# Down product of the experts: high-part products first, relu row turned in halves, one row turn moved behind a down product

**Trace summary.** The page is one execution under the profiler, slowest core; times in us unless marked ns, Lnnn a source line. Parts: engine busy times, 40 slices in busy tenths (PEclk is TensorE's granted clock), DMA queues, the critical chain, the costliest instruction groups (busy, mean ns, idle before and its releaser), DMA issues.

```text
span 1036.3 us, 19975 instructions
## 1 busy us (share of the span) xinstructions
PE 982.6 (95%) x5694; PEld 790.3 (76%) x5695; DVE 515.8 (50%) x1227; ACT 439.5 (42%) x767; POOL 309.5 (30%) x653
## 2 busy tenths in 40 slices
PE   5779999999999999999989799999999999999994
PEld 2557777777787777888768688888888888888883
DVE  2667676765667666766746522243352524422221
ACT  3536456655565546565542412142331423312210
POOL 2754221222222222345661212222221212211210
PEclk9889999999999999999999899999999999999997
DMA  9402322221232311611015711133161511111110
GB/s 341 158 11 82 92 83 92 92 87 54 74 94 93 92 31 42 214 45 44 27 52 183 275 60 41 45 127 122 41 205 49 192 51 41 49 42 41 41 45 25
DMA packets 64760, 92.63 MB, mean 89 GB/s; under 512 B 42944, under 2 KB 45120, under 8 KB 64704
## 3 DMA queue, kind: packets, MB, share of 16 engines
q1 hardware_dynamic: 55584, 61.96, 18.7%
q0 software_dynamic: 9120, 29.97, 8.4%
HBM read 70.37 MB, written 21.54 MB: 89 GB/s over the span
## 4 chain that ended last, share of the span: by engine, by line
PE 89%; POOL 3%; DVE 2%; issue 2%; ACT 2%; DMA 1%; SPq 0%; POOLq 0%; ACTq 0%; DVEq 0%
PE ps L1447 40%; PE ps L1540 19%; PE ps L1454 9%; PE ps L1512 7%; PE ps L1521 3%; PE ps L1483 3%; PE ps L1561 2%; PE ps L1422 2%; PE ps L1440 2%; PE ps L1402 2%; POOL w_scaled L466 1%; PE ps L1411 1%; POOL w_sum L468 1%; DMA qb<-y_sorted 1%; POOL w_in L453 0%
## 5 line engine op out<-in xcount | busy, mean ns | idle before, releaser
L1540 PE MATMUL ps<-w_out,zr 128*128 128x512 f32 x864 | 226.1, 406 | 2.5 <-ACT w_out L654 2.5
L1447 PE MATMUL ps<-W,zr 128*128 (+1 forms) x912 | 221.1, 399 | 2.6 <-DVE zr L1206 2.6
L1447 PE MATMUL ps<-W,xr 128*128 (+1 forms) x912 | 219.3, 396 | 2.8 <-POOL small L604 2.8
L1447 PEld LDWEIGHTS ps<-W,zr 128*128 128x128 f32 x912 | 171.3, 191 | 37.4 <-issue 2.8
L1447 PEld LDWEIGHTS ps<-W,xr 128*128 128x128 f32 x912 | 169.5, 189 | 37.2 <-DVE xr L1201 2.8
L1540 PEld LDWEIGHTS ps<-w_out,zr 128*128 128x128 f32 x864 | 153.1, 188 | 40.3 <-issue 6.9
L480 POOL TENSOR_TENSOR small<-half 128x1 f32<-128x1 f32 x78 | 24.6, 315 | 324.0 <-DVE yb L1218 186.7
L876 ACT ACTIVATE zr<-ps 128x1024 fp32r<-128x1024 f32 x38 | 39.0, 1026 | 193.8 <-PE ps L1454 193.8
L1218 DVE TENSOR_SCALAR yb<-ps,gate 128x512 f32<-128x512 f32 x38 | 28.5, 751 | 130.8 <-PE ps L1447 130.7
L1201 DVE TENSOR_TENSOR xr<-ps,xr 128x512 fp32r<-128x512 f32 x39 | 26.9, 691 | 133.1 <-ACT xr L866 127.7
L871 ACT ACTIVATE hbuf<-ps 128x1024 f32<-128x1024 f32 x38 | 38.8, 1022 | 126.1 <-PE ps L1447 126.1
(11 more groups left out here) (224 smaller groups left out, 1417.2 us busy)
## 6 DMA issues: line engine op xcount, KB each, us to landing
raw_e<-w_exp SPq DMA_DIRECT2D x48, 512.0 KB, 5.3
qb<-y_sorted POOLq DMA_DIRECT2D x40, 257.0 KB, 3.0
vb<-v_t SPq DMA_DIRECT2D x16, 640.0 KB, 5.3
kb<-k_t SPq DMA_DIRECT2D x16, 576.0 KB, 4.3
qb<-q_t SPq DMA_DIRECT2D x144, 64.0 KB
y_sorted<-pad SPq DMA_DIRECT2D x8, 257.0 KB, 3.4
raw_in<-w_moe SPq DMA_DIRECT2D x4, 512.0 KB, 9.4
raw_out<-w_moe SPq DMA_DIRECT2D x4, 512.0 KB, 8.3
```

Source lines behind the costliest of these rows:

```text
L1447: mm = nc.tensor.matmul(dst, lhs[:, a, k * P:(k + 1) * P], rhs(b, cols), start=(first and n == 0), stop=(last and n == 2))
L1540: mm = nc.tensor.matmul(y_ps, zr[:, a, k * P:(k + 1) * P], w_out[:, b, k * D:(k + 1) * D], start=(n == 0), stop=(n == 3 * KF - 1))
```

**Starting point.**

- median of the runs: 1038.8 us (1038.77 to 1038.83)
- profiled execution, its own time: 1037.98 us
- its span: 1036.3 us
- TensorE matmul busy: 982.6 us (95%)
- VectorE, ScalarE, GpSimd busy: 515.8, 439.5, 309.5 us
- TensorE share of the chain that ended last: 89%

**Reference program.**

```python
def _moe2_ref(x, w_gate, w1, w2):
    N, D = x.shape            # 4608, 512
    E = w_gate.shape[1]       # 8;  w1 is (8, 512, 1024), w2 is (8, 1024, 512)
    logits = x @ w_gate
    expert_idx = np.argmax(logits, axis=1)
...
    gate_w = probs[np.arange(N), expert_idx]
    out = np.zeros((N, D), dtype=np.float32)
    for e in range(E):
        mask = expert_idx == e
        if not mask.any():
            continue
        xe = x[mask]
        h = np.maximum(xe @ w1[e], 0.0)
        ye = h @ w2[e]
        out[mask] = gate_w[mask, None] * ye
    return out.astype(np.float32)
```

**Modification.** In an expert's down product all eight high-by-high products come first, then the eight of the high part with the weights' low part, and the eight with the relu row's low part last. The relu row is turned in two halves that are signalled apart, and ScalarE makes its high part half by half; the down product waits for the first half at its start, for the second at its fifth matmul and for the low part at its seventeenth. ScalarE's relu and row split, and VectorE's row split, come ahead of the first half of the weight split instead of behind it. Ahead of the loop, the row turn of tile 3 comes behind the down product of tile 1.

```diff
--- before.py
+++ after.py
@@ -867,13 +867,14 @@
 
             def e_relu(t):
                 act.wait_ge(e_hidden, t + 1)
-                wait(act, e_hidden_turned, t)
+                wait(act, e_hidden_turned, 2 * t)
                 nc.scalar.activation(hbuf[:].rearrange("p (a b) -> p a b", a=2), h_ps, ACT.Relu).then_inc(e_relu_done, 1)
 
             def e_h_hi(t):
-                act.wait_ge(e_hidden_turned, t + 1)
                 wait(act, e_product, t)
-                nc.scalar.activation(zr[:, 0, :].rearrange("p (a b) -> p a b", a=2), t_ps, ACT.Copy).then_inc(e_hidden_hi, 1)
+                for h in range(2):
+                    act.wait_ge(e_hidden_turned, 2 * t + 1 + h)
+                    nc.scalar.activation(zr[:, 0, h * 512:(h + 1) * 512], t_ps[:, h, :], ACT.Copy).then_inc(e_hidden_hi, 1)
 
             def e_split_hi(o, par, chunks):
 
@@ -887,11 +888,11 @@
                 par = act.value_load(tab_e[0:1, 1, bass.ds(t, 1)], min_val=0, max_val=1)
                 split = act.value_load(tab_e[0:1, 2, bass.ds(t, 1)], min_val=0, max_val=1)
                 other = act.snap(1 - par)
+                e_relu(t)
+                e_x_hi(t + 1)
                 with act.If(split == 1):
                     wait(act, e_hidden, t)
                     e_split_hi(o, other, range(NCH // 2))
-                e_relu(t)
-                e_x_hi(t + 1)
                 e_h_hi(t)
                 with act.If(split == 1):
                     wait(act, e_product, t)
@@ -1202,7 +1203,7 @@
 
 
             def e_h_lo(t):
-                dve.wait_ge(e_hidden_hi, t + 1)
+                dve.wait_ge(e_hidden_hi, 2 * t + 2)
                 nc.vector.tensor_tensor(zr[:, 1, :].rearrange("p (a b) -> p a b", a=2), t_ps,
                                         zr[:, 0, :].bitcast(F32).rearrange("p (a b) -> p a b", a=2),
                                         ALU.subtract).then_inc(e_hidden_lo, 1)
@@ -1308,9 +1309,9 @@
                 par = dve.value_load(tab_e[0:1, 1, bass.ds(t, 1)], min_val=0, max_val=1)
                 split = dve.value_load(tab_e[0:1, 2, bass.ds(t, 1)], min_val=0, max_val=1)
                 other = dve.snap(1 - par)
+                e_x_lo(t + 1)
                 with dve.If(split == 1):
                     e_split_lo(o, other, range(NCH // 2))
-                e_x_lo(t + 1)
                 e_gate(t - 1)
                 e_out(t - 1)
                 e_h_lo(t)
@@ -1524,6 +1525,7 @@
 
 
             DOWN = [(a, b, k) for a, b in ((0, 0), (1, 0), (0, 1)) for k in range(KF)]
+            EDOWN = [(a, b, k) for a, b in ((0, 0), (0, 1), (1, 0)) for k in range(KF)]
 
             def y_down(t, first, last):
                 for n in range(first, last):
@@ -1592,12 +1594,6 @@
                         mm = products(h_ps[:, h, :], xr, k, weights(par), k * F + h * 512, k == 0, k == KD - 1)
                 return mm
 
-            def down(par, chunks=range(KF)):
-
-                for k in chunks:
-                    mm = products(y_ps, zr, k, weights(par), KD * F + k * D, k == 0, k == KF - 1)
-                return mm
-
             def e_turn_x(t):
                 pe.wait_ge(e_rows_in, 16 * (t + 1))
                 wait(pe, e_x_lo_done, t)
@@ -1613,15 +1609,24 @@
                     mm.then_inc(e_hidden, 1)
 
             def e_down(t, o, par):
-                pe.wait_ge(e_hidden_lo, t + 1)
                 wait(pe, e_out_ready, t)
                 pe.wait_ge(expert_lo_done, o * NCH + NCH)
-                down(par).then_inc(e_product, 1)
+                of = weights(par)
+                for n in range(3 * KF):
+                    a, b, k = EDOWN[n]
+                    if n in (0, KF // 2):
+                        pe.wait_ge(e_hidden_hi, 2 * t + 1 + (n > 0))
+                    if n == 2 * KF:
+                        pe.wait_ge(e_hidden_lo, t + 1)
+                    mm = nc.tensor.matmul(y_ps, zr[:, a, k * P:(k + 1) * P], of(b, KD * F + k * D),
+                                          start=(n == 0), stop=(n == 3 * KF - 1))
+                mm.then_inc(e_product, 1)
 
             def e_turn_h(t):
                 pe.wait_ge(e_relu_done, t + 1)
                 wait(pe, e_hidden_lo, t)
-                turn(t_ps, hbuf, KF, e_hidden_turned)
+                for h in range(2):
+                    turn(t_ps[:, h, :], hbuf[:, h * 512:(h + 1) * 512], KF // 2, e_hidden_turned)
 
             def tile_weights(t):
 
@@ -1726,8 +1731,8 @@
             e_down(0, 0, 0)
             e_turn_h(1)
             e_up(2, 0, 0)
+            e_down(1, 0, 0)
             e_turn_x(3)
-            e_down(1, 0, 0)
             e_turn_h(2)
             pe.wait_ge(tables_done, 1)
             last_tile = pe.value_load(tab_x[0:1, E + 1:E + 2], min_val=NT - 1, max_val=NT + E - 2)
```

**After the run.** The edit saved 0.95% of the run time.

The changed kernel took 1028.27 us (median; 1027.37 to 1031.21) against 1038.78 us (1038.55 to 1038.83) before: ratio 0.9905, interval 0.989 to 0.9919. It is faster by 10.5 us (8.4 to 11.4 us by the interval), and the forecast of 1027.9 us (1026.0 to 1031.0) holds.

The account below looks back on a forecast made before the run. TensorE was taken as the whole chain in the expert loop, so only its two standstills could move: 1038.8 us minus 7.2 at the seam and 3.7 at the tail gave 1027.9 us, range 1026.0 to 1031.0.

Parts of the forecast that it names:

- The loop gives nothing: Expert loop: TensorE is the whole chain, 12.26 us a tile with no gap; all its instructions stay, so no gain there.
- The strongest way to end slower: Down products: extra waits break TensorE's stream by 0.4 us in each of 38, 15 us come back, ending near 1043.
- The seam: Entry into the expert loop, up to tile 3's up product: 7.2 us gained, including 5.2 of waiting and 2.2 of clock.
- given back 0.8 us: Ahead of tile 3's up product: the new wait for its rows' split and hand-over costs 0.8 us of the gain.
- some 4 us of slack: Moved splits on ScalarE and VectorE: they have some 4 us of slack in the loop.
- The tail: Last down product: starts near 1014.5 instead of 1016.6 with half the high part, takes 5.7 us; 3.7 us gained.
- that part of the forecast: Last down product's duration: 5.7 us instead of 7.34 us after the change.

**Why the prediction was right.**

**What made the kernel faster.** TensorE sets the time, and it stood still at two places in the expert stage: 5.56 us where the rows of tile 3 were awaited, and 2.57 us ahead of the last down product. The change puts tile 1's down product into the first stop and lets the last one start without its low part. Counted between the same two events in both profiles, VectorE's gated output of tile 0 and the last one (454.95 and 445.48 us), the first place gave 5.77 us, the second 3.75 us, and the 429.4 us between them nothing. With the row turn alone put back, the 5.56 us stop returned as 5.62 us, the product behind it took 8.04 us again, and only 3.70 us of gain stayed; the move alone, on the kernel before, brought tile 3's up product forward by 4.73 us and the ratio to 0.9954 (0.9937 to 0.9972).

**The loop gives nothing: right.** A tile takes 12.26 us before and after, and the waits inside the down product cost nothing that shows (24 matmuls in 5.47 us both times). The strongest way to end slower, 0.4 us lost in each down product, did not come.

**The seam, forecast 7.2 us, measured 5.77: right mechanism, size too large.** Tile 3's up product was to start at 577.6 us; it started at 578.94. The turns ended at 577.39 us instead of 576.8, mostly because the rows landed 7.04 us from issue and not 6.49; this time was between 6.1 and 7.0 us in the profiles. Then TensorE stood still for 1.55 us ahead of the up product, where the sum had given back 0.8 us: that term is the one that was too small. (Another 0.2 us of the 7.2 was never there: the forecast took the start before as 584.9 us, and the timeline has 584.67.) What made the new wait longer is something that the sum did not have. ScalarE and VectorE were done with tile 3's rows at 577.87 us, and TensorE should have followed some 0.3 us later, but its own sequencer (PEldq in the lines below) was still loading numbers from a table in SBUF. These are the loads of the kernel after (line, operation, count, ns shortest/median/longest, first to last start): the last tile's number, then the expert's and the buffer's of tile 3.

```profile
L1738 PEldq TENSOR_LOAD <-tab_x x1: 485/485/485, 576.0 to 576.0; - x1
...
L1633 PEldq TENSOR_LOAD <-tab_e x4: 303/310/412, 577.1 to 594.3; - x4
L1634 PEldq TENSOR_LOAD <-tab_e x4: 303/308/310, 577.9 to 595.2; - x4
```

Before, the two loads for tile 3 ran at 582.7 and 583.5 us, while the array still worked off queued products, and cost nothing:

```profile
L1628 PEldq TENSOR_LOAD <-tab_e x4: 302/314/359, 582.7 to 599.5; - x4
...
L1629 PEldq TENSOR_LOAD <-tab_e x3: 302/307/311, 583.5 to 595.2; - x3
```

In the changed kernel the sequencer is held at the row turn until the rows land at 575.86, so the loads come after it and stand open. With one of the three moved ahead of the row turn, the up product followed the row split by 0.26 us instead of 1.07, and the last output came 0.76 us sooner. The Trainium skill ("DMA: Bandwidth & Descriptors", section Latency and other measured facts) gives `tensor_load` a floor of about 600 ns. The traces agree if the whole step is meant, 0.6 to 0.7 us from one table load to the next on ScalarE and 0.8 us on TensorE; the load alone is recorded at 0.3 to 0.5 us.

**Every part has its share at the seam.** With relu and row split behind the weight split again, the up product started 1.04 us later and the stretch between the two events took 2.6 us more, 1.6 us of it by a fallen clock behind stops of 0.80 and 1.86 us; with the move alone the stop at the same place was 1.75 us and the clock held. That reorder only pays together with the down product's late wait for the low part. With the low part awaited at the start, tile 2's down product started 1.37 us later behind tile 3's up product. And with that early wait and the relu row whole, the stretch took 449.02 us with the reorder, against 448.79 us for the move alone, which has the same wait and no reorder. The forecast's "some 4 us of slack" holds in the loop, not at the seam.

**The tail, forecast 3.7 us, measured 3.75: right in sum, in part by luck.** 2.14 us is the shorter stop, 0.43 instead of 2.57 us. Of that, about 1.8 us comes from not waiting for the low part (with that wait put back the stop was 2.20 us) and 0.37 us from the halves (with the row whole as well it was 2.57 us). The other 1.6 us is the clock, 7.34 against 5.73 us for the same 24 matmuls, and the shorter stop is not shown to be its cause. In two other kernels, one with the new order of products and one with the old, the stop was 2.57 us too and the product took 5.72 and 5.73 us. So that part of the forecast came true in this pair of profiles, and it is not shown to be the change's work. It is not shown to be chance alone either: with the row turn put back, which leaves little but the tail as a gain, the runs were faster than before by 3.4 to 6.9 us (ratio 0.9934 to 0.9967), more than the 2.14 us of the shorter stop. These runs don't say in how many executions of the kernel before the clock falls there.

**What stays open.** The forecast's 10.9 us lies 0.4 us from the medians' 10.5 but 1.4 us from the 9.47 us that the profiles account for, so its closeness is in part luck. The profiled execution of the kernel before was 0.8 us faster than that kernel's median and the one after 0.2 us slower than its own; that is the 1 us between medians and profiles, and its cause is open. Single executions differ by up to 4 us.

**What to carry to other kernels.**

Where one engine sets the time, look for the few places where it stands still and ask which finished work could go there: one moved call gave 4.7 us, where 429 us of gapless loop gave nothing. In a sum of split products, put those first whose operands are ready first. When a stop is removed, what its length had hidden comes into view: here the sequencer's table loads, which belong ahead of the wait that holds the engine, not behind it.

**What the runs showed of the hardware.**

- After a stop of 2.57 us the granted clock fell to its lower level (1.2 GHz) for part of the next product in one profile (24 matmuls in 7.34 us, 0.78 of full speed from 1015 to 1020) and stayed at 2.4 GHz in two (5.72 and 5.73 us, 1.00). After two stops of 0.80 and 1.86 us, with one turn between, it fell (7.36 us, 0.83 from 580 to 590); after a single one of 1.75 us it did not (5.74 us). The length of the stop alone doesn't tell. After 5.6 us it fell in both profiles that had such a stop (8.02 and 8.04 us, 0.71 and 0.73 from 570 to 580). The Trainium skill ("TensorE: Matmul & The Clock Gate", Part 1: The HAM clock gate) calls the activity monitor free-running, and the number of slow matmuls at a kernel's start run-variable. The traces show nothing of that start here; that the same stop of 2.57 us went both ways fits it.
- From one load of a number from SBUF into a register to the next, the sequencers took 0.6 to 0.9 us at the loop's entry. ScalarE's four loads there started at 569.1, 570.0, 570.6 and 571.3 us, and its relu at 571.97, though the tables were ready at 569.07.
